# The last batches' tokens' softmax under the next stage, the state's transposes between those of x, and scores transposed ahead of reads

### What does this kernel compute?

```python
scores = scale * x @ state.T;   a  = softmax(scores)    # tokens look at the state
xread = a @ state
scores2 = scale * state @ x.T;  a2 = softmax(scores2)   # the state looks at the tokens
sread = a2 @ x
x = concatenate([xread, sread], axis=2)                 # 8 x (512 + 32) rows of 512 per batch
x = ((x @ w_a) * (x @ w_b)) @ w_out                     # first MLP, 512 -> 1536 -> 512
h = x @ w_in                                            # second MLP, 512 -> 2048 -> 512
out = (h - tanh(h)) @ w_out2
```

### What does the change do?

State: the first four batches' rows are loaded by ScalarE's queue, the last four by SyncE's, behind x of batch 1. Each half is transposed through the ring between the second and third transposes of x of batch 0 and 1. The score scale goes into the copy of the transposed state, and the softmaxes drop it (the tokens' weights take it in their inverse). x of batch 1 is requested only when x of batch 0 has landed, part by part.

Loop: score transposes stand ahead of the read transpose, the copies of `a2` ahead of the tokens' exponential, and the negated maximum of the states comes from one instruction.

End: the exponential, inverse and transposes of the tokens of the last two batches, and the score transposes of the last, move into block 0 of the first MLP; `state_products(0)` stands ahead of the last `a2` transposes, and the first high part of the weights is made by GpSimd.

```diff
 # SyncE
             def load_x(i):
                 for u in range(KC):
-                    if i > 1:
+                    if i == 1:
+
+                        sp.wait_ge(x_loaded[0][u], 16)
+                    elif i > 1:
                         sp.wait_ge(x_ready, KC * (i - 2) + u + 1)
...
             load_x(0)
             load_x(1)
+            for b in range(B // 2, B):
+                load_state(b)
             load_x(2)
 # GpSimd
-            for i in range(1, B + 1):
+            for i in range(1, B - 1):
                 normalise(i - 1)
                 if i + 2 < B:
                     unstage(i + 2)
-                if i in (5, 7):
-                    split_wo((i - 5) // 2)
-            for k in range(2, F1 // 2):
+                if i > 4:
+                    split_wo(i - 5)
+
+            pool.wait_ge(wab_loaded[0], 32)
+            pool.wait_ge(sread_mm, 2 * (B - 1))
+            pool.tensor_copy(wch[0][:, :, :, :], wab[:, 0, :, :, 0:P]).then_inc(wc_high, 1)
+            split_wo(2)
+            for i in range(B - 2, B):
+                normalise(i)
+            for k in range(3, F1 // 2):
                 split_wo(k)
 # TensorE
-            for grp in range(2):
-                state_transposes(grp)
             for i in range(B + 1):
                 if i < B:
-                    x_transposes(i)
+                    x_transposes(i, (0, 1))
+                    if i < 2:
+                        state_transposes(i)
+                    x_transposes(i, (2, 3))
+                if 0 < i < B:
+                    score_transposes(i - 1)
                 if i > 1:
                     read_transpose(i - 2)
-                if i > 0:
-                    score_transposes(i - 1)
-                if i > 1:
+                if 1 < i < B:
                     a1_transposes(i - 2)
+                if i == B:
...
+                    state_products(0)
                 if i > 0:
                     a2_transposes(i - 1)
...
-            state_products(0)
+            pe.wait_ge(exp2_done, 2 * B)
+            pe.wait_ge(st_copied, 2 * B)
             state_products(1)
             read_transpose(B - 1)
...
                     if idx == 0 and f == 1:
-                        pe.wait_ge(sw_low, 2)
+                        pe.wait_ge(sw_low, 4)
+                        score_transposes(B - 1)
+                    if idx == 0 and f == 4:
+                        pe.wait_ge(shifted, 2 * B)
+                        a1_transposes(B - 2)
+                    if idx == 0 and f == 6:
+                        pe.wait_ge(at_dve, B - 1)
+                        pe.wait_ge(at_act, B - 1)
                         a1_transposes(B - 1)
 # ScalarE
-            for b in range(B):
+            for b in range(B // 2):
                 load_state(b)
-            for grp in range(2):
-                copy_state(grp)
...
                 if i > 0:
-                    exp_tokens(i - 1)
                     copy_a2(i - 1)
-                if i < B:
-                    copy_scores(i)
+                    if i < B - 1:
+                        exp_tokens(i - 1)
+                copy_scores(i)
+
+            exp_states(B - 1, 0)
+            exp_states(B - 1, 1)
+            copy_reads(B - 2)
+            copy_a2(B - 1)
...
-            round_w(0)
-            copy_reads(B - 1)
             for e in range(2):
                 round_sw(0, e)
+            copy_reads(B - 1)
             round_w(1)
...
-                    if idx == 0 and f == 1:
-                        copy_a1(B - 1)
+                    if idx == 0 and f in (1, 2):
+                        exp_tokens(B - 3 + f)
+                    if idx == 0 and f in (4, 6):
+                        copy_a1(B - 4 + f // 2)
 # VectorE
-                    dve.reduce_max(max2[:, e:e + 1], st[:, e, :], AX_X).then_inc(max2_done, 1)
-                    dve.wait_ge(max2_done, 2 * i + e + 1)
-                    dve.tensor_scalar(bias2[:, e:e + 1], max2[:, e:e + 1], -SCALE, None, ALU.mult).then_inc(bias2_ready, 1)
+                    dve.tensor_reduce(bias2[:, e:e + 1], st[:, e, :], AX_X, ALU.max, negate=True).then_inc(bias2_ready, 1)
...
-                if i > 0:
+                if 0 < i < B - 1:
                     invert_tokens(i - 1)
-                if i < B:
-                    max_states(i)
-            scale_reads(B - 1)
+                max_states(i)
+            scale_reads(B - 2)
+            read_remainder(B - 2)
+            invert_states(B - 1)
...
             w_remainder(0)
+            scale_reads(B - 1)
             read_remainder(B - 1)
...
                     if idx == 0 and f == 1:
-                        copy_a1(B - 1)
+                        shift_tokens(B - 1)
+                    if idx == 0 and f in (2, 3):
+                        invert_tokens(B - 4 + f)
+                    if idx == 0 and f in (4, 6):
+                        copy_a1(B - 4 + f // 2)
```

More of the change, by code:

```diff
@@ L75, in build @@
         s_loaded = [sem(f"s_loaded_{g}") for g in range(2)]
-        stt_mm, stt_copied = sem("stt_mm"), sem("stt_copied")
+        stt_copied = sem("stt_copied")
         x_loaded, x_ready = [[sem(f"x_loaded_{r}_{u}") for u in range(KC)] for r in range(2)], sem("x_ready")
@@ L80, in build @@
         st_mm, st_copied = sem("st_mm"), sem("st_copied")
-        max2_done, bias2_ready, exp2_done = sem("max2_done"), sem("bias2_ready"), sem("exp2_done")
+        bias2_ready, exp2_done = sem("bias2_ready"), sem("exp2_done")
         eps2_done, inv2_ready = sem("eps2_done"), sem("inv2_ready")
@@ L115, in state_bank @@
         def state_bank(k, e):
-            return banks[((6, 2)[k] if k < 2 else (4, 6)[k % 2]) + e]
+            return banks[((1, 6)[k] if k < 2 else (4, 6)[k % 2]) + e]
         read_ps, readt_ps = sr_ps[:, 0:P], sr_ps[:, P:2 * P]
@@ L172, in build @@
         max1, sum1, eps1, inv1 = (sb(attn, n, [P, QC * H]) for n in ("max1", "sum1", "eps1", "inv1"))
-        max2, bias2, sum2, eps2, inv2 = (sb(attn, n, [P, 2]) for n in ("max2", "bias2", "sum2", "eps2", "inv2"))
+        bias2, sum2, eps2, inv2 = (sb(attn, n, [P, 2]) for n in ("bias2", "sum2", "eps2", "inv2"))
         attn.close()
@@ L220, in build @@
                 for u in range(KC):
+                    if u == 2 and i < 2:
+                        note(("t", i), stt_copied, i + 1)
                     note(("x", i, u), xt_copied, KC * i + u + 1)
-            if i > 0:
+            if 0 < i < B:
                 for half in range(2):
                     note(("s", i - 1, half), shifted, 2 * (i - 1) + half + 1)
-            if i > 1:
+            if 1 < i < B:
                 note(("a1", i - 2, 0), at_dve, i - 1)
@@ L230, in build @@
                     note(("a2", i - 1, half), a2t_copied, 2 * (i - 1) + half + 1)
+        late = [(name, j, half) for name, j in (("s", B - 1), ("a1", B - 2), ("a1", B - 1)) for half in range(2)]
         def ring_count(key):
-            return place[key] + 1
+            return 1 + (place[key] if key in place else len(free_after) + late.index(key))
         def bank_of(key):
             return ring[place[key] % 5] if key in place else sw_ps[key[2]]
-        RING_USES = len(free_after)
-        def last_a1(q):
-            return RING_USES + q + 1
         block = outer.enter_context(nc.Block())
@@ L247, in _, with load_state @@
         def _(sp):
+            def load_state(b):
+                rows = slice((b % 4) * NS, (b % 4 + 1) * NS)
+                sp.dma_start(sn[rows, b // 4, :].rearrange("n (h d) -> n h d", h=H),
+                             state_v[b, :, :, :]).then_inc(s_loaded[b // 4], 16)
             def load_x(i):
                 for u in range(KC):
-                    if i > 1:
+                    if i == 1:
+                        sp.wait_ge(x_loaded[0][u], 16)
+                    elif i > 1:
                         sp.wait_ge(x_ready, KC * (i - 2) + u + 1)
@@ L283, in _ @@
                     load_wab(i - 5)
[L285 to L290, removed]
+            load_wo(2)
+            load_wo(3)
+            load_wab(4)
+            load_wab(5)
+            store_at(B - 2)
+            load_wo(4)
+            store_at(B - 1)
+            load_wo(5)
             def load_at(blk):
@@ L423, in state_transposes, with x_transposes @@
                 pe.wait_ge(s_loaded[grp], 64)
+                ring_wait(("t", grp))
                 for u in range(KC):
[L425 to L429, removed]
+                    mm = pe.transpose(bank_of(("t", grp))[:, u * P:(u + 1) * P], sn[:, grp, u * P:(u + 1) * P], ident[:, :])
+                mm.then_inc(ring_mm, 1)
+            def x_transposes(i, us):
+                for u in us:
                     pe.wait_ge(x_ready, KC * i + u + 1)
@@ L445, in score_transposes @@
                 for half in range(2):
-                    ring_wait(("s", j, half))
+                    if j < B - 1:
+                        ring_wait(("s", j, half))
                     for c in (2 * half, 2 * half + 1):
@@ L456, in a1_transposes @@
```

(70 more changed lines are left out.)

### What does the profiler show before the change?

One profiled execution on the slowest core, in us unless ns is written; L12 is line 12 of the kernel. 1 busy time (PEld: TensorE's weight loads), 2 busy tenths in 40 slices (PEclk: granted clock), 3 DMA queues, 4 the chain that ended last, 5 costly groups with the idle time before them and its releaser, 6 DMA issues.

```text
span 1469.0 us, 20369 instructions
## 1 busy us (share of the span) xinstructions
PE 1432.2 (97%) x7840; PEld 1159.6 (79%) x7840; DVE 779.9 (53%) x1273; ACT 593.2 (40%) x1116; POOL 93.0 (6%) x78
## 2 busy tenths in 40 slices
PE   5789999999999999999999999999999999999998
PEld 4679777777777777777788888888888888888887
DVE  4875343434343433333575656566665665656565
ACT  5853232323232323233454444344444444444443
POOL 3533000000101000013000000000000000000000
PEclk9999999999999999999999999999999999999999
DMA  6551001001010201011120101010010101001000
GB/s 208 195 178 54 29 12 33 29 16 42 31 61 13 72 1 72 1 58 44 58 73 14 44 1 57 0 57 0 0 57 0 57 0 47 10 0 43 0 29 15
DMA packets 36865, 62.77 MB, mean 43 GB/s; under 512 B 4288, under 2 KB 27840, under 8 KB 33728
## 3 DMA queue, kind: packets, MB, share of 16 engines
q1 hardware_dynamic: 34432, 61.09, 12.4%
q10 hardware_dynamic: 2368, 0.79, 0.2%
HBM read 39.85 MB, written 22.02 MB: 42 GB/s over the span
## 4 chain that ended last, share of the span: by engine, by line
PE 91%; DVE 1%; ACT 1%; issue 0%; DVEq 0%; ACTq 0%
PE bank L25 30%; PE bank L26 29%; PE bank L27 29%; PE bank L508 3%; DVE wcl L949 0%; DVE neg L1019 0%; DVE g L1021 0%; DVE neg L1011 0%; ACT third L825 0%; ACT h L824 0%; DVE mask L1013 0%; DVE gl L1005 0%; ACT gh L820 0%; DVE abl L965 0%; ACT wch L761 0%
## 5 line engine op out<-in xcount | busy, mean ns | idle before, releaser
L820 ACT CAST gh<-g 128x512 fp32r<-128x512 f32 (+1 forms) x144 | 86.0, 597 | 311.0 <-DVE g L1021 311.0
L963 DVE TENSOR_TENSOR ab<-ab,bank 128x512 f32<-128x512 f32 (+1 forms) x108 | 71.0, 658 | 251.8 <-PE bank L27 234.5
L1011 DVE SCALAR_TENSOR_TENSOR neg<-third,h 128x512 f32<-128x512 f32 (+1 forms) x144 | 95.5, 663 | 150.4 <-ACT third L825 150.3
L25 PE MATMUL bank<-abh,wo 128*128 128x512 f32 (+1 forms) x432 | 165.7, 384 | 0.1
L26 PE MATMUL bank<-abl,wo 128*128 128x512 f32 (+1 forms) x432 | 163.2, 378 | 0.0
L27 PE MATMUL bank<-abh,wo 128*128 128x512 f32 (+1 forms) x432 | 162.9, 377 | 0.0
L25 PE MATMUL bank<-ath,swh 128*128 128x512 f32 x384 | 149.4, 389 | 0.0
L26 PE MATMUL bank<-atl,swh 128*128 128x512 f32 x384 | 149.4, 389 | 0.0
L27 PE MATMUL bank<-ath,swl 128*128 128x512 f32 x384 | 149.4, 389 | 0.0
L1005 DVE TENSOR_TENSOR gl<-g,gh 128x512 fp32r<-128x512 f32 (+1 forms) x144 | 95.4, 662 | 91.4 <-ACT gh L820 91.4
L775 ACT COPY ab<-bank 128x512 f32<-128x512 f32 (+1 forms) x108 | 60.8, 563 | 205.4 <-PE bank L27 185.5
(11 more groups left out here) (115 smaller groups left out, 2938.3 us busy)
## 6 DMA issues: line engine op xcount, KB each, us to landing
x_stage<-in_x_dram SPq DMA_DIRECT2D x32, 256.0 KB, 5.4
x_d<-y SPq DMA_DIRECT2D x8, 1024.0 KB, 5.1
x_raw<-x_d SPq DMA_DIRECT2D x8, 1024.0 KB, 6.3
out_dram<-y SPq DMA_DIRECT2D x8, 1024.0 KB, 4.6
at_d<-at SPq DMA_DIRECT2D x8, 512.0 KB, 3.5
at_raw<-at_d SPq DMA_DIRECT2D x8, 512.0 KB, 5.8
stage<-in_moe_w_in_dram SPq DMA_DIRECT2D x16, 256.0 KB, 4.3
stage<-in_moe_w_out_dram SPq DMA_DIRECT2D x16, 256.0 KB, 4.6
```

Of the source, the lines that this page charges most:

```text
L25: pe.matmul(out, w_hi, m_hi, start=first, stop=False)
L820: act.copy(gh[(f - 1) % 3][:, 0:n], g[(f - 1) % 2][:, 0:n]).then_inc(g_high, 1)
L963: dve.tensor_tensor(ab[:, 0:n], ab[:, 0:n], hidden_bank(idx, f, 1)[:, 0:n], ALU.mult).then_inc(ab_done, 1)
L1011: dve.scalar_tensor_tensor(out=neg[s][:, 0:n], in0=third[s][:, 0:n], scalar=1.0, in1=h[s][:, 0:n], op0=ALU.subtract, op1=ALU.mult).then_in ...
```

### How long did it take before?

| what | before |
|---|---|
| median of three runs | 1471.52 us (1471.37 to 1472.22) |
| profiled execution, its own time | 1471.18 us |
| span of that execution in the trace | 1469.0 us |
| PE busy | 1432.2 us, 97% of the span |
| DVE / ACT / POOL busy | 779.9 / 593.2 / 93.0 us |
| PE busy in 10 to 90 us | 61.0 us of 80 |
| PE busy in 100 to 140 us | 39.7 us of 40 |
| granted TensorE clock, mean | 0.998; 0.83 in 80 to 90 us |

### What was predicted before the run?

TensorE, nearly without a gap from the first MLP's first hidden product, sets the end; attention before it is bounded by waits between engines. 6.5 + 3 + 6 - 2 - 1 = 12.5 us off 1471.5 gives 1459.0 us, range 1454.0 to 1465.0.

### Did it help?

New time over old: 0.9914, so faster.

The kernel after takes 1459.08 us (median of four runs, 1457.45 to 1459.50) against 1471.44 us before, measured beside it: a ratio of 0.9914, with a 95% interval of 0.9896 to 0.9931. The program is 12.4 us shorter.

The account below looks back on a forecast made before the run.

Parts of the forecast that it names:

- 6.5 us gained at the start: Start of attention: transposing batch 0 first brings batch 1's scores near 17 instead of 23.62 us, 6.5 us gained.
- 3 us in the loop: Attention loop: copying state weights ahead of the tokens' exponential and transposing scores ahead of reads shortens TensorE's waits; 3 us counted.
- 6 us at the end: Last scores to first hidden product: 16.3 us before, an estimate of 10 us after, so 6 us gained.
- 2 us of moved transposes: Full stretch of the first MLP: two sets of transposes of 1.04 us each move in, 2 us back.
- 1 us of stall in block 0: Full stretch: VectorE's moved reductions compete with the weights' remainders, 1 us of stall allowed.
- batch 0's scores near 9 us and batch 1's near 17 us: Start: expected score times, against 17.00 us for batch 0 and 23.62 us for batch 1 before.
- TensorE's waits of 8.8 us for the copies of `a2` and of 2.9 us for the reads: Loop: TensorE's waits for transposed state weights' copies and scaled reads, both to be shortened by the new orders.
- the discount to 3 us: Loop: ScalarE and VectorE are then close to full, so only 3 us of the shortened waits is counted.
- The nine steps of some 1.05 us: End: about nine dependent steps of some 1.05 us each remain, an estimate of 10 us.
- the 6 us that would have eaten up the end's gain: Slower case: VectorE stalls TensorE 6 us, start and loop gain nothing, about 1474 us; chance of over 0.2% slower 0.03.

### Why the prediction came out right, though three of its terms did not

**The sum.** Four stretches of TensorE's time count: the start, up to the scores of batch 1; the loop, from there to the scores of batch 7; the end, from there to the first hidden product of the first MLP; and that MLP's block 0, up to the first product of block 1. The forecast was 1459.0 us, by 6.5 us gained at the start, 3 us in the loop and 6 us at the end, less 2 us of moved transposes and 1 us of stall in block 0. Measured 1459.08 us; by the traces 4.0, 5.5 and 6.2 us, less 3.8 us. The path was right: the first MLP starts earlier, and nothing behind its block 0 changed. That the total is so close is luck: the start fell short by 2.5 us and the loop gave 2.5 us more, for reasons that have nothing to do with each other.

**Main cause of the measured time.** TensorE waited less in attention: from the first instruction to the first product of the tokens' blocks it is 145.37 us before and 133.49 us after. With the start alone put back (all of the state transposed ahead of x) the kernel took 1463.48 us, 4.4 us more than the kernel after; with the loop's two orders put back (ScalarE's exponential ahead of the copies of `a2`, TensorE's read transpose ahead of the score transposes) 1463.38 us, 4.3 us more, with a loop 5.3 us longer in the trace. With the end put back alone (the tokens' softmax of the last batches inside attention again) it took 1458.75 us, which is within the scatter of the kernel after; by the traces the rearranged end is worth 1.3 us. So the large gain in a single stretch (6.2 us at the end) is not where the time comes from: 3.8 us of it are given back in block 0, and 1.1 us of it is not the rearrangement's, as the paragraph on the end shows.

**Start, foreseen 6.5 us, measured 4.0 us.** The mechanism was right: the second half of the state stood in the way, and with that order put back batch 1's scores stood at 23.34 us. The step that failed was the expected times, batch 0's scores near 9 us and batch 1's near 17 us (measured 11.04 and 19.58 us). The missing term was TensorE's rate: the work now starts at 5.40 us on an engine that has done nothing, the first eight transposes of x take 2.31 us (1.04 us later on), and batch 0's scores take 1.96 us instead of 1.09 us. With 18 unused transposes of the identity put ahead of everything, while x was still on its way, batch 0's scores came at 9.55 us and batch 1's at 16.66 us, near the forecast. The Trainium skill, page "TensorE: Matmul & The Clock Gate", Part 1, says that the engine starts at the lower of two rates (1.2 and 2.4 GHz) and activity releases it; this case's matmul lengths agree (1.96 against 1.09 us).

**Loop, foreseen 3 us, measured 5.5 us.** The forecast took TensorE's waits of 8.8 us for the copies of `a2` and of 2.9 us for the reads as the loop's, but these are the waits of the first 200 us; 3.4 us of the first and 1.7 us of the second stand in the end. TensorE's waits in the loop alone (23.7 to 75.3 us before, 19.6 to 65.8 us after):

```profile
PE bank L497 <- ACT a2t L706: 5.4, 5, 1.2
...
PE bank L441 <- DVE reads L866: 1.2, 1, 1.2
```

```profile
PE bank L460 <- DVE reads L905: 1.9, 6, 0.7
```

Those for the copies went whole, 5.4 us; those for the reads did not get shorter, though the forecast said so. The step that failed is the discount to 3 us, that ScalarE and VectorE would be too full to follow. The window of 24 to 64 us before (busy us of PE, PEld, DVE, ACT, POOL; granted clock, DMA share, GB/s):

```profile
24.00:64.00 40.00, 33.57 (x597) 26.68 (x581) 34.00 (x79) 33.34 (x72) 20.36 (x25) 1.00 0.56 186
```

And the window of 20 to 60 us after:

```profile
20.00:60.00 40.00, 38.04 (x687) 29.00 (x672) 34.92 (x76) 37.89 (x79) 22.73 (x27) 1.00 0.69 227
```

ScalarE went from 33.34 to 37.89 us of 40, so it was full only afterwards: before, its idle time was the other half of TensorE's wait, as the order put back showed (1.03 us of the one, 0.80 us of the other in each batch). Of the loop's gain, ScalarE's order carries 3.5 us (49.79 us with it alone put back), TensorE's order 1.7 us (51.54 us with both back), and 0.2 us is left for all else, VectorE's two operations fewer among it. This split goes by the order in which things were undone: TensorE's order alone and VectorE's operations alone were not put back.

**End, foreseen 6 us, measured 6.2 us.** The nine steps of some 1.05 us gave the length of the stretch (10.13 us), but the gain agrees partly by luck. With the end put back alone this stretch takes 15.24 us, not the 16.30 us of before, so the rearrangement is worth 5.1 us. The other 1.1 us go with TensorE's rate. Two sets of transposes in the end of the kernel before, 1.04 us each elsewhere:

```profile
81.26 1.91 PE L450 MATMUL bank<-ident,st 128*128 128x128 f32 x8
82.97 1.75 PE L460 MATMUL bank<-ident,a 128*128 128x128 f32 x8
```

And the whole stretch as a window, in the kernel before and in the one with the end put back (busy us and instructions of PE, PEld, DVE, ACT, POOL; granted clock, DMA share, GB/s):

```profile
75.38:91.68 16.30, 10.02 (x203) 7.07 (x203) 13.33 (x30) 9.46 (x18) 7.17 (x4) 0.90 0.60 185
```

```profile
64.61:79.85 15.24, 8.75 (x203) 5.47 (x203) 14.37 (x28) 10.04 (x19) 7.17 (x4) 1.00 0.58 192
```

The same 203 matmuls took 1.3 us more at the granted clock of 0.90, while TensorE's idle time is about the same (6.3 and 6.5 us). In the kernel before the clock fell after two waits of 1.68 and 1.75 us; why it fell there and not in the other run is not shown.

**Block 0, foreseen 3 us lost, measured 3.8 us.** Three sets of transposes now stand there instead of one; they take 3.4 us of TensorE's time with a wait of 0.75 us in it (83.29 to 85.08 us, then 0.79 us twice) against 1.33 us, which is 2.0 us more. The rest, 1.8 us, is short stops, 0.58 us of it in two that the profile puts down to VectorE. In the forecast's terms the two added sets cost 1.6 us (0.79 us each), and what was too small is the stall: 2.2 us instead of 1 us. It stayed far from the 6 us that would have eaten up the end's gain. Timelines of GpSimd and VectorE in the kernel after: GpSimd's splitting, and the weights' remainders on VectorE beside it (82.05 us) and free of it (86.78 us):

```profile
81.55 2.39 POOL L398 TENSOR_TENSOR wo<-stage,wo 128x1024 fp32r<-128x1024 f32 x1
...
82.05 2.97 DVE L987 TENSOR_TENSOR wcl<-wab,wch 128x1024 fp32r<-128x1024 f32 x1
...
86.78 1.23 DVE L987 TENSOR_TENSOR wcl<-wab,wch 128x1024 fp32r<-128x1024 f32 x1 [0.52 <-ACT wch L799]
```

GpSimd's subtraction runs from 81.55 us for 2.39 us, and TensorE's wait of 0.75 us ends on the remainder that took 2.97 us. The Trainium skill, page "SBUF — State Buffer", section "Who interferes with whom", says that a VectorE instruction with two inputs from SBUF contends with a GpSimd instruction that reads SBUF; the 2.97 against 1.23 us agree.

**What stays open.** Whether x of batch 1 held back does anything was not tried alone; the trace shows no earlier x of batch 0 (its first part is taken over by GpSimd at 4.64 us after, 4.21 us before). And the worth of the end and of ScalarE's order alone rests on the traces, one execution of each kernel, not on the timed medians.

### What carries over to other kernels?

Where an engine runs in program order, put the work that another engine waits for ahead of the work that nobody waits for yet: one swapped pair of calls on ScalarE gave 3.5 us of the loop in the traces, because the two engines' idle times were halves of the same wait. Work moved under a full stretch is not free: of the 5.1 us that the rearranged end gained, 3.8 us came back as work and stops in the stretch that took it in. When you forecast when the first work is done, count the program's first matmuls at the lower rate: here the first eight transposes of x took 2.31 us, later ones 1.04 us. And before you credit a stretch's gain to your change, look at the granted clock in it before and after: at the end 1.1 of 6.2 us were the clock's.

### What did the hardware show that was not expected?

The stretch at the lower rate at the start differs between runs of the same start: batch 0's scores take 1.96 us in the kernel after and in the one with both loop orders back, and 1.09 us in the two with the end or ScalarE's order back, and batch 1's scores stand at 19.58, 19.27, 18.34 and 17.71 us accordingly. That is as much as some parts of the change are worth, so two traces can differ by 1 to 2 us with the same code; how much of it is in the timed medians is not shown. The granted clock does not show it: the window of 10 to 20 us in the kernel after (columns as in the windows above) reads 1.00, the first number behind the busy times, while the scores in it take 1.96 us, nearly twice as long as later ones.

```profile
10.00:20.00 10.00, 7.98 (x62) 5.43 (x68) 4.19 (x8) 6.45 (x15) 3.70 (x6) 1.00 1.00 307
```
